# Local maxima for the first chunk, and an earlier place for loads, scores and low weights ahead of the dense loop

### What does this kernel compute?

```python
for t in range(S):                              # mLSTM attention, B=2, 8 heads, S=768, D=40
    m_new = np.maximum(f[:, :, t] + m, i[:, :, t])
    C = exp(f + m - m_new) * C + exp(i - m_new) * outer(vt, kt)
    n = exp(f + m - m_new) * n + exp(i - m_new) * kt;  m = m_new
    y[:, :, t] = sigmoid(o) * (C @ qt) / max(|n . qt|, 1)
x = y as 1536 x 320
h = x @ w_in                                    # 320 -> 2048
x = (h * sigmoid(1.702 * h)) @ w_out            # 2048 -> 320
p = probs / (probs.sum(-1) + 1e-9)
out = sum over 4 experts of p[:, e] * (relu(x @ w1[e]) @ w2[e])   # 320 -> 1024 -> 320
```

### Which lines change?

For unit 0 the row maxima are taken from `amax`, the scan inside the chunk, negated into a tile of its own (`neg_first`), and no longer from `negM`, which follows the chain over all chunks. On TensorE unit 0's first maxima stand before the chain's last row, its scores and second maxima right behind it, and the warm-up matmuls between are gone. ScalarE's first exponents stand before the carry exponents, VectorE's first weighing before the copies of the chain's results. Unit 4's score operands are loaded before the third block of up weights and its values after it; the scores of unit 4 stand behind unit 3's state, with five warm-up matmuls after them where there were eight. The low parts of up weights 1 and 2 are made in the list before the loop, those of up weights 3 and down weights 2 and 3 in earlier slots.

```diff
-ALONE_PE = ((0, MAXIMA_B), (0, SCORE), (3, WARM),
-            (0, VALUES_A), (1, MAXIMA_A), (0, VALUES_B), (1, SCORE), (0, STATE), (1, MAXIMA_B),
+ALONE_PE = ((0, VALUES_A), (1, MAXIMA_A), (0, VALUES_B), (1, SCORE), (0, STATE), (1, MAXIMA_B),
...
-            (3, VALUES_A), (4, WARM), (2, TRANSPOSE), (3, VALUES_B), (4, SCORE), (3, INTER), (3, STATE),
-            (8, WARM), (3, TRANSPOSE), (6, WARM))
+            (3, VALUES_A), (4, WARM), (2, TRANSPOSE), (3, VALUES_B), (3, INTER), (3, STATE), (4, SCORE),
+            (5, WARM), (3, TRANSPOSE), (6, WARM))
-ALONE_ACT = ((0, EXPS_A), (0, EXPS_B), (0, GATE), (0, HI, UP_PART), (1, EXPS_A), (1, EXPS_B), (1, GATE),
+ALONE_ACT = ((0, EXPS_B), (0, GATE), (0, HI, UP_PART), (1, EXPS_A), (1, EXPS_B), (1, GATE),
...
-             (3, EXPS_A), (1, TRANSPOSE), (1, HI, UP_PART), (3, EXPS_B), (3, GATE), (2, TRANSPOSE), (4, EXPS_A), (3, TRANSPOSE))
+             (3, EXPS_A), (1, TRANSPOSE), (1, HI, UP_PART), (3, EXPS_B), (3, GATE), (2, TRANSPOSE), (4, EXPS_A), (2, HI, UP_PART), (3, TRANSPOSE))
...
-              (3, CARRIED), (3, KEYS), (4, ARGS), (1, LO, UP_PART, 1), (4, CARRIED), (4, KEYS), (1, LO, UP_PART, 2))
+              (3, CARRIED), (3, KEYS), (4, ARGS), (1, LO, UP_PART, 1), (1, LO, UP_PART, 2), (4, CARRIED), (4, KEYS),
+              (2, LO, UP_PART, 0), (2, LO, UP_PART, 1), (2, LO, UP_PART, 2))
...
-LO_BESIDE = {3: ((2, UP_PART, 0),), 5: ((2, UP_PART, 1),), 8: ((2, UP_PART, 2),),
-             11: ((1, DOWN_PART, 0), (1, DOWN_PART, 1)), 13: ((3, UP_PART, 0),), 16: ((3, UP_PART, 1),),
-             17: ((3, UP_PART, 2),), 19: ((2, DOWN_PART, 0), (2, DOWN_PART, 1)),
-             25: ((3, DOWN_PART, 0), (3, DOWN_PART, 1))}
+LO_BESIDE = {3: ((3, UP_PART, 0),), 5: ((3, UP_PART, 1),), 8: ((3, UP_PART, 2),),
+             11: ((1, DOWN_PART, 0), (1, DOWN_PART, 1)), 13: ((2, DOWN_PART, 0),), 17: ((2, DOWN_PART, 1),),
+             19: ((3, DOWN_PART, 0), (3, DOWN_PART, 1))}
-        def next_unit(u):
-
-            sp.wait_ge(exp_done, 2 * (u - 1))
+        def next_scores(u):
+
             if u >= UPG:
+                if u >= UPG + 2:
+                    sp.wait_ge(exp_done, 2 * (u - 1))
                 load_floors(u)
...
             load_qk(u)
+
+        def next_values(u):
+
             sp.wait_ge(kw_done, passed_before(u - 1))
...
         next_unit(3)
+        next_scores(4)
         load_up(2)
+        next_values(4)
         load_down(1)
-        next_unit(4)
         load_up(3)
...
-        keep_warm(DNB[1], 7)
+        keep_warm(DNB[1], 6)
         pe.wait_ge(ident_in, 16)
+        pe.wait_ge(gate_chain, A_LINK)
+        nc.tensor.transpose(NUM[1][:, 0:NROW], a_t[:, :], ident[0:NROW, 0:NROW]).then_inc(aT_done, 1)
         pe.wait_ge(gate_rows, 1)
...
-        keep_warm(DNB[1], 2)
+        pe.wait_ge(mask_ready, 2)
+        pe.wait_ge(neg_first_done, 1)
+        attention(0, MAXIMA_A)
         pe.wait_ge(mrow_ready, 1)
...
-        keep_warm(DNB[1], 1)
-        pe.wait_ge(mask_ready, 2)
-        pe.wait_ge(negM_done, 1)
-        attention(0, MAXIMA_A)
+        attention(0, SCORE)
+        attention(0, MAXIMA_B)
         pe.wait_ge(carry_done, 2)
...
+        dve.wait_ge(gate_rows, 1)
+        v.tensor_scalar(neg_first[:, :], amax[:, :], -1.0, None, ALU.mult).then_inc(neg_first_done, 1)
+        dve.wait_ge(aT_done, 1)
+        v.tensor_copy(aT[:, :], NUM[1][:, 0:NROW]).then_inc(aT_ready, 1)
```

More of the change, by code:

```diff
@@ L111 @@
 UP_PART, DOWN_PART = 0, 1
-ALONE_PE = ((0, MAXIMA_B), (0, SCORE), (3, WARM),
-            (0, VALUES_A), (1, MAXIMA_A), (0, VALUES_B), (1, SCORE), (0, STATE), (1, MAXIMA_B),
+ALONE_PE = ((0, VALUES_A), (1, MAXIMA_A), (0, VALUES_B), (1, SCORE), (0, STATE), (1, MAXIMA_B),
             (1, VALUES_A), (2, MAXIMA_A), (0, TRANSPOSE), (1, VALUES_B), (2, SCORE), (1, INTER), (1, STATE), (2, MAXIMA_B),
             (2, VALUES_A), (3, MAXIMA_A), (1, TRANSPOSE), (2, VALUES_B), (3, SCORE), (2, INTER), (2, STATE), (3, MAXIMA_B),
-            (3, VALUES_A), (4, WARM), (2, TRANSPOSE), (3, VALUES_B), (4, SCORE), (3, INTER), (3, STATE),
-            (8, WARM), (3, TRANSPOSE), (6, WARM))
-ALONE_ACT = ((0, EXPS_A), (0, EXPS_B), (0, GATE), (0, HI, UP_PART), (1, EXPS_A), (1, EXPS_B), (1, GATE),
+            (3, VALUES_A), (4, WARM), (2, TRANSPOSE), (3, VALUES_B), (3, INTER), (3, STATE), (4, SCORE),
+            (5, WARM), (3, TRANSPOSE), (6, WARM))
+ALONE_ACT = ((0, EXPS_B), (0, GATE), (0, HI, UP_PART), (1, EXPS_A), (1, EXPS_B), (1, GATE),
              (2, EXPS_A), (0, TRANSPOSE), (0, HI, DOWN_PART), (2, EXPS_B), (2, GATE),
-             (3, EXPS_A), (1, TRANSPOSE), (1, HI, UP_PART), (3, EXPS_B), (3, GATE), (2, TRANSPOSE), (4, EXPS_A), (3, TRANSPOSE))
-ALONE_DVE = ((0, WEIGH_A), (0, WEIGH_B), (1, WEIGH_A), (0, FINISH), (1, WEIGH_B), (0, FADE),
+             (3, EXPS_A), (1, TRANSPOSE), (1, HI, UP_PART), (3, EXPS_B), (3, GATE), (2, TRANSPOSE), (4, EXPS_A), (2, HI, UP_PART), (3, TRANSPOSE))
+ALONE_DVE = ((0, WEIGH_B), (1, WEIGH_A), (0, FINISH), (1, WEIGH_B), (0, FADE),
              (2, WEIGH_A), (0, TRANSPOSE), (1, FINISH), (2, WEIGH_B), (1, FADE),
@@ L126 @@
               (0, LO, DOWN_PART, 0), (2, CARRIED), (2, KEYS), (0, LO, DOWN_PART, 1), (1, LO, UP_PART, 0),
-              (3, CARRIED), (3, KEYS), (4, ARGS), (1, LO, UP_PART, 1), (4, CARRIED), (4, KEYS), (1, LO, UP_PART, 2))
-LO_BESIDE = {3: ((2, UP_PART, 0),), 5: ((2, UP_PART, 1),), 8: ((2, UP_PART, 2),),
-             11: ((1, DOWN_PART, 0), (1, DOWN_PART, 1)), 13: ((3, UP_PART, 0),), 16: ((3, UP_PART, 1),),
-             17: ((3, UP_PART, 2),), 19: ((2, DOWN_PART, 0), (2, DOWN_PART, 1)),
-             25: ((3, DOWN_PART, 0), (3, DOWN_PART, 1))}
-HI_BESIDE = {2: (2, UP_PART), 10: (1, DOWN_PART), 12: (3, UP_PART), 18: (2, DOWN_PART), 24: (3, DOWN_PART)}
+              (3, CARRIED), (3, KEYS), (4, ARGS), (1, LO, UP_PART, 1), (1, LO, UP_PART, 2), (4, CARRIED), (4, KEYS),
[3 more added lines that the diff above has]
+             19: ((3, DOWN_PART, 0), (3, DOWN_PART, 1))}
+HI_BESIDE = {2: (3, UP_PART), 10: (1, DOWN_PART), 12: (2, DOWN_PART), 18: (3, DOWN_PART)}
 KU = 3
@@ L225, in build @@
     negM, at, _ = sb("negM", [NROW, P], F32, at)
+    neg_first, at, _ = sb("neg_first", [NROW, P], F32, at)
     carry, at, _ = sb("carry", [NROW, P], F32, at)
@@ L282, in build @@
     mask_made, mask_ready, aT_done, aT_ready, max_done = map(sem, ("mask_made", "mask_ready", "aT_done", "aT_ready", "max_done"))
+    neg_first_done = sem("neg_first_done")
+    A_LINK = 5
     up_in = [sem(f"up_in{s}") for s in range(SLOTS)]
@@ L361, in next_unit @@
             load_kvo(u)
+        def next_unit(u):
+            next_scores(u)
+            next_values(u)
         def load_up(h):
@@ L453, in attention @@
                     row = u * H + half * HALF + j
-                    last = mm(MAX[half][:, j * P:(j + 1) * P], ident[0:NROW, row:row + 1].to_broadcast([NROW, P]), negM[:, :],
+                    last = mm(MAX[half][:, j * P:(j + 1) * P], ident[0:NROW, row:row + 1].to_broadcast([NROW, P]),
+                              (neg_first if u == 0 else negM)[:, :],
                               start=False, stop=j == HALF - 1, skip_group_check=True)
@@ L571, in _ @@
         mm(NUM[0][0:1, P:P + NROW], amax[:, P - 1:P], ident[0:NROW, 0:NROW], start=True, stop=True).then_inc(gates_T, 1)
-        nc.tensor.transpose(NUM[1][:, 0:NROW], a_t[:, :], ident[0:NROW, 0:NROW]).then_inc(aT_done, 1)
-        keep_warm(DNB[1], 2)
+        pe.wait_ge(mask_ready, 2)
+        pe.wait_ge(neg_first_done, 1)
+        attention(0, MAXIMA_A)
         pe.wait_ge(mrow_ready, 1)
         mm(NUM[0][0:NROW, 256:257], mrow[:, :, :, :].rearrange("o b c h -> o (b c h)"), one[:, :], start=True, stop=True).then_inc(gates_T, 1)
-        keep_warm(DNB[1], 1)
-        pe.wait_ge(mask_ready, 2)
-        pe.wait_ge(negM_done, 1)
-        attention(0, MAXIMA_A)
+        attention(0, SCORE)
+        attention(0, MAXIMA_B)
         pe.wait_ge(carry_done, 2)
@@ L589, in _ @@
             else:
-                if stage == VALUES_A and u == 0:
+                if stage == VALUES_B and u == 0:
                     pe.wait_ge(gates_copied, 1)
@@ L721, in _ @@
         go(mask_b[:, :], mask[:, :], ACT.Copy).then_inc(mask_ready, 1)
+        act.wait_ge(aT_ready, 1)
+        attention(0, EXPS_A)
         act.wait_ge(negM_done, 1)
@@ L730, in _ @@
             else:
-                if stage == EXPS_A and u == 0:
-                    act.wait_ge(aT_ready, 1)
                 attention(u, stage)
@@ L877, in _ @@
         v.tensor_copy(mrow[:, :, :, :], mseq[:, :, :, :].rearrange("o b h c -> o b c h")).then_inc(mrow_ready, 1)
-        dve.wait_ge(aT_done, 1)
-        v.tensor_copy(aT[:, :], NUM[1][:, 0:NROW]).then_inc(aT_ready, 1)
         dve.wait_ge(gates_T, 2)
@@ L884, in _ @@
         v.tensor_copy(dcol[:, :], carry[:, P - 1:P].to_broadcast([NROW, P])).then_inc(dcol_done, 1)
+        attention(0, WEIGH_A)
         dve.wait_ge(gates_T, 3)
```

### Where does the old version spend its time?

How to read it: one execution, slowest core, us unless ns; L and a number is a source line. 1 busy time by engine, 2 the same in 40 slices (tenths; PEclk the granted TensorE clock), 3 DMA queues, 4 the chain that set the end, 5 groups by cost and what they waited for, 6 DMA issues and landing times.

```text
span 605.8 us, 9343 instructions
## 1 busy us (share of the span) xinstructions
PE 595.0 (98%) x3764; PEld 536.5 (89%) x3769; DVE 253.2 (42%) x549; ACT 168.1 (28%) x361; POOL 176.1 (29%) x123
## 2 busy tenths in 40 slices
PE   8989999999999999999999999999999999999998
PEld 5968888989989899989999999999999999999997
DVE  3645344455445654463333333333333333333332
ACT  5525554255522533231111111111111111111110
POOL 4654866526432236660320320321400000000000
PEclk9999999999999999999999999999999999999999
DMA  7793221222100122210110111011100000000012
GB/s 255 270 316 106 68 73 63 101 74 79 51 2 1 52 95 98 95 45 1 52 44 12 41 44 54 0 44 53 44 0 1 0 1 1 0 1 1 0 44 88
DMA packets 10832, 35.89 MB, mean 59 GB/s; under 512 B 1448, under 2 KB 3400, under 8 KB 10792
## 3 DMA queue, kind: packets, MB, share of 16 engines
q1 hardware_dynamic: 10792, 35.32, 17.0%
HBM read 33.25 MB, written 2.06 MB: 58 GB/s over the span
## 4 chain that ended last, share of the span: by engine, by line
PE 93%; POOL 3%; DMA 1%; DVE 1%; issue 1%; SPq 1%; ACT 0%; DVEq 0%
PE bank L512 13%; PE bank L514 13%; PE bank L513 13%; PE bank L504 11%; PE bank L505 11%; PE bank L503 11%; PE bank L500 6%; PE bank L501 5%; PE bank L467 3%; PE bank L445 2%; PE bank L476 1%; POOL g_lo L317 1%; DMA qk<-qk_d 1%; POOL up_lo L937 1%; PE bank L485 1%
## 5 line engine op out<-in xcount | busy, mean ns | idle before, releaser
L512 PE MATMUL bank<-dn_hi,g_lo 128*128 128x320 f32 x576 | 179.1, 311 | 0.0
L514 PE MATMUL bank<-dn_hi,g_hi 128*128 128x320 f32 x576 | 178.0, 309 | 0.0
L513 PE MATMUL bank<-dn_lo,g_hi 128*128 128x320 f32 x576 | 177.9, 309 | 0.0
L741 ACT ACTIVATE g_hi<-bank 128x512 fp32r<-128x512 f32 x96 | 57.4, 598 | 272.0 <-PE bank L505 272.0
L915 DVE SCALAR_TENSOR_TENSOR g_lo<-bank,g_hi 128x512 fp32r<-128x512 f32 x96 | 66.2, 691 | 117.8 <-ACT g_hi L741 117.6
L504 PE MATMUL bank<-xT,up_lo 128*128 128x512 f32 x288 | 112.3, 390 | 0.0
L505 PE MATMUL bank<-xT,up_hi 128*128 128x512 f32 x288 | 112.2, 390 | 0.0
L503 PE MATMUL bank<-xT,up_hi 128*128 128x512 f32 x288 | 112.2, 390 | 0.0
L512 PEld LDWEIGHTS bank<-dn_hi,g_lo 128*128 128x128 f32 x576 | 108.2, 188 | 1.1
L513 PEld LDWEIGHTS bank<-dn_lo,g_hi 128*128 128x128 f32 x576 | 108.2, 188 | 1.0
L514 PEld LDWEIGHTS bank<-dn_hi,g_hi 128*128 128x128 f32 x576 | 108.1, 188 | 0.0
(11 more groups left out here) (108 smaller groups left out, 530.8 us busy)
## 6 DMA issues: line engine op xcount, KB each, us to landing
up_raw<-up_d SPq DMA_DIRECT2D x12, 768.0 KB, 5.1
dn_raw<-down_d SPq DMA_DIRECT2D x12, 640.0 KB, 3.9
kvo<-kvo_d SPq DMA_DIRECT2D x12, 488.0 KB, 3.5
negB<-floors_d SPq DMA_DIRECT2D x8, 512.0 KB, 3.7
qk<-qk_d SPq DMA_DIRECT2D x24, 160.0 KB
carB<-carries_d SPq DMA_DIRECT2D x20, 80.0 KB
out_d<-acc SPq DMA_DIRECT2D x2, 640.0 KB, 3.4
out_d<-acc SPq DMA_DIRECT2D x4, 160.0 KB, 2.2
```

The source lines that it names most:

```text
L512: mm(dst[:, 0:DM], g_lo[:, par, f, toks], dn_hi[s][:, f, :], start=f == 0, stop=False)
L513: mm(dst[:, 0:DM], g_hi[:, par, f, toks], dn_lo[s][:, f, :], start=False, stop=False)
L514: last = mm(dst[:, 0:DM], g_hi[:, par, f, toks], dn_hi[s][:, f, :], start=False, stop=f == NF - 1)
L741: go(g_hi[:, j % 2, f, :], UPB[f][:, :], ACT.Relu).then_inc(hi2_done, 1)
```

### How fast was the old version?

| | |
|---|---|
| median of 3 runs | 609.46 us (607.46 to 632.26) |
| profiled execution, its span | 607.74 us, 605.8 us |
| TensorE matmul busy | 595.0 us (98%) |
| TensorE weight load busy | 536.5 us (89%) |
| VectorE, ScalarE, GpSimd busy | 253.2, 168.1, 176.1 us |
| matmul groups of the dense layers, the costliest | 179.1, 178.0, 177.9, 112.3, 112.2, 112.2 us |
| granted TensorE clock | full (9 or more tenths) in all 40 slices |
| DMA share, 25 to 30, 30 to 35, 35 to 40, 40 to 50 us | 0.99, 0.89, 1.02, 0.74 |

### What was expected?

TensorE, 595.0 of 605.8 us busy, was taken to bound the kernel. Start, unit 4's scores and low weights, 2.4 us each, sum to 7.2; 6.5 kept, from 607.74 to 609.46, gives 601.5 us, range 599 to 605.5.

### Did it help?

New time over old: 0.9862, so faster.

The changed kernel takes 601.32 us, median of four runs (600.54 to 611.21). Against the kernel before the ratio is 0.9862, 95% interval 0.9821 to 0.9904: 1.4% faster, clear of the noise, and under the 2% that counts as faster. The median before, 620.8 us over its now four runs, holds two slow runs at 632 us that the ratio leaves out, as it leaves out the 611.21. The profiled execution took 600.64 us where the one before took 607.74; both have a granted TensorE clock of 1.0 as their mean, and 7.1 us is what the change gave between them.

What follows compares the result with a forecast made beforehand.

Steps and rivals of the forecast that it cites:

- three terms: Savings at the start, at unit 4's scores and at the waits for low weights, summing to 7.2 us.
- a reserve of 0.7: Only 6.5 of 7.2 us kept, because transfers do not speed up with TensorE and some handoff will reappear.
- the whole lead of the start lasts: First values near 9.5 us instead of 11.88, and those 2.4 us counted in full in the sum.
- a stall costs what the matmul's wait shows: The two TensorE waits for low weights, 2.4 us together, were counted as the whole saving there.
- The low weights: Two waits, 2.4 us together, go as those subtractions move into GpSimd's idle time before the loop.
- Unit 4's scores: End of stand-alone attention: earlier load, scores moved behind unit 3's state; about 2.4 of 2.6 us come off.
- The start: Maxima from the chunk's own scan begin at about 5.1 instead of 7.22 us; 2.4 us come off.
- TensorE itself is the limit: At the start, maxima and scores take 3.7 us, the chain's small matmuls about 0.7; first values near 9.5.
- only three stretches could pay: Nearly all TensorE idle time lies in the first 91 us: start, end of stand-alone attention, low-weight waits.
- The strongest way to the other side: ScalarE splits the third weight block before unit 3's transposes are copied; if it lands late, time about 612 us.

### Why the prediction's sum held, and which of its steps failed

The prediction said 601.5 us (599 to 605.5), the kernel took 601.32. It reached that from three terms, 2.4 + 2.4 + 2.4 = 7.2, less a reserve of 0.7. The traces give 1.80 + 2.42 + 2.98 = 7.20 us between spans of 605.8 and 598.6. The main cause is that TensorE, 98% busy before, stood idle for 7.45 us of its first 91, and the change filled or removed that idle time in three places one behind the other (2.30 are left); what came off TensorE's chain there came off the end. With one part put back at a time, the kernel lost about that part's share and kept the rest.

Two steps failed, in opposite directions: that the whole lead of the start lasts (2.4 forecast, 1.80 left), and that a stall costs what the matmul's wait shows (2.4 forecast, 2.98 measured).

**The low weights were the largest part, and were under-sized.** The prediction took 2.4 us from the matmuls' waits. Behind the first dense matmul 2.98 us came off, and with the weight splits alone put back that stretch was 2.90 us longer again; that kernel took 603.34 us where the changed one took 600.54, both with a mean clock of 0.999. The step that failed was to read the price of a stall from the matmul's idle time: the matmul before it is shown with its modelled, overlapping end, while the weight load, which had stood still for 3.0 us, shows the hole in the stream.

**Unit 4's scores were sized right**, at 2.4 for a measured 2.42. The early load is what removes the wait of 1.46 us while the scores stand in their old place: with only the place put back the first dense matmul moved by 1.0 us (0.89 of it from the scores) and no wait returned. The new place hides the scores' own 0.89 us under the division. With only the order of the loads put back, and the wait for exponents ahead of them, two runs with a mean clock of 1.0 took 601.00 and 601.68 for 600.64, so by these times most of the wait stays away then as well: either part alone seems to remove most of it, and the two overlap. No trace shows the scores in their new place reached on time with the load late.

**The start was over-sized.** The step that failed was that TensorE itself is the limit from the first maxima on, so that 2.4 us would last. In the changed kernel's trace the first values came 2.05 us earlier and 1.80 were left at unit 3's second values. The first 0.35 of the miss was pace, as the first maxima took 2.03 us where they took 1.1 before; most of the rest a wait of 0.16 us for unit 2's score operands, whose load was issued only 0.60 us earlier than before. But without the slow pace no more would have been kept. In other kernels with the same start the first values came as early as 8.7 us, 3.2 earlier than before and more than the prediction hoped for, and unit 3's scores still began no earlier than 25.87, 1.79 ahead of before, because they or unit 2's then waited up to 1.2 us for operands. The lead ends where the transfers are. With unit 2's operands loaded at once its scores no longer waited, and the next two steps waited 0.69 and 0.8 us instead. That the start is worth 1.8 us rests on the traces of the kernel before and the changed one; with only the start put back the kernel took 604.1 us at a mean clock of 0.997, 2.1 more than the changed kernel's run of 601.99 at that clock, which fits.

**The reserve was right in its reason and wrong in its amount.** Transfers did not speed up with TensorE, as the prediction said, and that holds the start to 1.8; the low weights gave 0.6 more than was counted. The two errors cancelled, so that 7.2 came off where 6.5 were expected to. That the sum came out is luck, and so is the last of the agreement: 6.5 off 607.74 to 609.46 is 601.2 to 603.0, in which 601.5 stands near the lower end, and the median of 601.32 lies between runs of 600.64 and 601.99.

**That only three stretches could pay was not shown.** The prediction put nearly all of TensorE's idle time into the first 91 us. It was 7.45 of 10.8 us; 2.9 more lie in the last 5.8 us of the span, and the change left them.

**The strongest way to the other side did not come up.** It was that the split of the third weight block on ScalarE would hold up the copies of unit 3's transposes. The split ran from 33.32 to 34.80, and ScalarE then idled 2.31 us before those copies.

What stays open: the exact worth of the early loads with the scores in their new place (0.4 to 1.0 us by two runs), and what makes the granted clock fall in some executions.

### What carries over to other kernels?

Where one engine is 98% busy, list its few waits with their place in time and add up only those; here three places gave the whole change. Price a TensorE stall by the idle time of the weight load: here it read 3.0 us where 2.98 came off, and the matmul's read 2.4. A lead won early in a stretch that is fed by transfers is kept only up to the next load that does not move with it, so look at when the operands of the following units land before counting it.

### What did the runs show of the hardware that was not expected?

Dips of TensorE's clock move the time by more than any one part of the change. On one chip the kernel before took 607.06 us in the one run with a mean granted clock of 1.000, and 610.42 to 611.07 in five with 0.994. Stretches at 0.50, the 1.2 GHz level, came in the part that is fed by transfers: in four profiled executions behind waits of TensorE for operands (1.18 us, 1.19, 0.88, and 0.69 with 0.8); but in the kernel with only the start put back a dip to 0.56 had no wait over 0.33 us on TensorE just before it, and the wait of 1.46 us in the profiled execution before brought none. So a wait mostly stands ahead of a fall, and these runs don't settle what makes it. The Trainium skill, in TensorE: Matmul & The Clock Gate, section HAM oscillation — how this bites in real kernels, tells that waits for DMA between short bursts of matmuls bring the clock down to half. The four executions with a fall to 0.50 agree in the order of wait and fall, but their waits were shorter than those of its example, and the one without a wait is not explained by it.

At the start, the same instructions were at half pace up to about 7.0 us in one execution and up to about 4.3 in another (first maxima 2.03 and 1.21 us), and with only the start put back up to about 31 us, while the granted clock reads 1.00 throughout. So a mean of 1.000 does not prove full pace: the kernel before also took 632.31 us in a run with that mean. The Trainium skill, in TensorE: Matmul & The Clock Gate, section What's actually happening, says that the throttled clock is the default and that activity releases it; the first warm-up matmuls, paced at 0.43 us against 0.21 later, agree, and they show that the column of the granted clock does not hold this first stretch.
